# Low passes of the packed products on two halves of the array, four heads at a time

## The diff under test

For each pair of heads (even, odd) the two high passes stay as they are. The low pass no longer multiplies the stacked low part of the packed values: the even head's runs on rows 0 to 63 alone, the odd head's on rows 64 to 127, with the odd head's high packed values copied there into `pp_odd`. The low part of w1 is kept for the head's own half only. A fill makes four heads in one go, where it made two; `packed_products` likewise. The order of the 32-row pieces in `g_raw` follows.

```diff
+        w1_lo_heads = sb("w1_lo_heads", [P, PAIRS, FG], F32R, scope=in_moe)
+        pp_odd = sb("pp_odd", [P, PAIRS, P], F32R, scope=in_moe)
...
             def split_heads(g, Q):
-                cols = slice(Q * 4 * FG, (Q + 1) * 4 * FG)
-                split_w1(g, Q, w1_hi[:, cols], w1_lo[:, cols])
+                heads = slice(4 * Q, 4 * Q + 4)
+                src = stage1[:].rearrange("p (h f) -> p h f", h=H)
+                wait_apart(pool, stage1_in, g * 32 + 32)
+                nc.gpsimd.tensor_copy(by_head_hi[:, heads, :], src[:, heads, :]).then_inc(w1_ready, 1)
+                pool.wait_ge(w1_ready, g * 4 + (2 * Q + 1 - 4))
+                for odd in range(2):
+                    rows, own = slice(odd * HALF, (odd + 1) * HALF), slice(4 * Q + odd, 4 * Q + 4, 2)
+                    done = nc.gpsimd.tensor_tensor(w1_lo_heads[rows, 2 * Q:2 * Q + 2, :], src[rows, own, :],
+                                                   by_head_hi[rows, own, :].bitcast(F32), ALU.subtract)
+                done.then_inc(w1_ready, 1)
+                pool.wait_ge(w1_ready, g * 4 + (2 * Q + 2 - 4))
...
             def hi_of_packed(b):
+                copy(pp_odd[HALF:P, :, b * NPACK:(b + 1) * NPACK],
+                     ppT[b % 2][HALF:P, :].rearrange("d (i o n) -> d i o n", o=2, n=NPACK)[:, :, 1, :])
...
-            def packed_products(g, Q, part):
...
-                for hq in range(2):
-                    h, dst = 4 * Q + 2 * part + hq, bank(GB + part)[:, hq * FG:(hq + 1) * FG]
-                    mm(dst, pp_parts[:, h, :], by_head_hi[:, h, :], True, False)
-                    last = mm(dst, pp_parts[:, h, :], by_head_lo[:, h, :], False, True)
+            def four_heads(Q):
                 for hq in range(2):
+                    pair, cols = 2 * Q + hq, slice(hq * FG, (hq + 1) * FG)
+                    dsts = [bank(GB + odd)[:, cols] for odd in range(2)]
+                    for odd in range(2):
+                        mm(dsts[odd], pp_parts[:, 2 * pair + odd, :], by_head_hi[:, 2 * pair + odd, :], True, False)
+                    mm(dsts[0], pp_parts[0:HALF, 2 * pair, :], w1_lo_heads[0:HALF, pair, :], False, True)
+                    last = mm(dsts[1], pp_odd[HALF:P, pair, :], w1_lo_heads[HALF:P, pair, :], False, True)
+                return last
...
             def group_of_seven(g, par):
...
-                        if t == t0 and n < 2 and ahead:
-                            fill(g + 1, 2 + n)
-                        if t == t0 and n >= 2 and ahead >= 2:
-                            fill(g + 2, n - 2)
+                        if t == t0 and n == 0 and ahead:
+                            fill(g + 1, 1)
+                        if t == t0 and n == 2 and ahead >= 2:
+                            fill(g + 2, 0)
```

More of the change, by code:

```diff
@@ L80, in attention_moe_mlp @@
         w1_hi = sb("w1_hi", [P, H * FG], F32R)
+        in_moe = ExitStack()
+        w1_lo_heads = sb("w1_lo_heads", [P, PAIRS, FG], F32R, scope=in_moe)
+        pp_odd = sb("pp_odd", [P, PAIRS, P], F32R, scope=in_moe)
+        in_moe.close()
         w1_lo = sb("w1_lo", [P, H * FG], F32R)
@@ L180, in raw_blocks @@
             return raw_of[par][:, b, :, :].rearrange("p u (f n) -> p (u f) n", f=FC)
-        by_head_hi, by_head_lo = (w[:].rearrange("p (h f) -> p h f", h=H) for w in (w1_hi, w1_lo))
+        by_head_hi = w1_hi[:].rearrange("p (h f) -> p h f", h=H)
         in_hi, in_lo = ([w[:, par * KT * FG:(par + 1) * KT * FG].rearrange("p (t f) -> p t f", t=KT)
@@ L329, in splits_until, with fills_until @@
             return g * B + (b + 1 - SEVEN * B)
-        def fills_until(g, j):
-            return g * 4 + (j + 1 - SEVEN * 4)
+        def fills_until(g, Q):
+            return g * QUADS + (Q + 1 - SEVEN * QUADS)
         def hidden_count(g, b, f):
@@ L462, in shifted @@
             part, hq, b = 1 - n // (2 * B), n // B % 2, n % B
-            dst = g_raw[(2 * part + hq) * NPACK:(2 * part + hq + 1) * NPACK, b, Q, :]
+            dst = g_raw[(2 * hq + part) * NPACK:(2 * hq + part + 1) * NPACK, b, Q, :]
             return dst, bank(GB + part)[b * NPACK:(b + 1) * NPACK, hq * FG:(hq + 1) * FG]
@@ L768, in heads_after_fill @@
             def heads_after_fill(g, Q):
-                pool.wait_ge(fill_full, fills_until(g - 1, 2 * Q + 1))
+                pool.wait_ge(fill_full, fills_until(g - 1, Q))
                 split_heads(g, Q)
@@ L798, in group_of_seven @@
                     else:
-                        pool.wait_ge(fill_full, fills_until(g + 1, 3))
+                        pool.wait_ge(fill_full, fills_until(g + 1, 1))
                         split_in(g + 2, par)
@@ L1119, in shift_fill @@
             def shift_fill(g, par, j):
-                act.wait_ge(fill_full, fills_until(g, j))
+                act.wait_ge(fill_full, fills_until(g, j // 2))
                 if j == 0 and not (isinstance(g, int) and g <= SEVEN + 1):
@@ L1126, in shift_fill @@
                 for hq in range(2):
-                    rows = slice((2 * part + hq) * NPACK, (2 * part + hq + 1) * NPACK)
+                    rows = slice((2 * hq + part) * NPACK, (2 * hq + part + 1) * NPACK)
                     for b in range(B):
@@ L1789, in three_passes, with packed_products @@
                 return last
-            def packed_products(g, Q, part):
[L1793 to L1798, removed]
-                for hq in range(2):
-                    h, dst = 4 * Q + 2 * part + hq, bank(GB + part)[:, hq * FG:(hq + 1) * FG]
-                    mm(dst, pp_parts[:, h, :], by_head_hi[:, h, :], True, False)
-                    last = mm(dst, pp_parts[:, h, :], by_head_lo[:, h, :], False, True)
-                if part == 1:
-                    last.then_inc(g_full, 1)
+            def four_heads(Q):
+                for hq in range(2):
+                    pair, cols = 2 * Q + hq, slice(hq * FG, (hq + 1) * FG)
[5 more added lines that the diff above has]
+                return last
+            def packed_products(g, Q):
+                pe.wait_ge(w1_ready, g * 4 + (2 * Q + 2 - 4))
+                if isinstance(g, int) and g == 1 and Q == 0:
+                    pe.wait_ge(first_split, 4)
+                else:
+                    pe.wait_ge(g_raw_ready, g * 2 * QUADS + (2 * Q - 2 * QUADS))
+                four_heads(Q).then_inc(g_full, 1)
             def first_products(Q, late):
@@ L2035, in last_of_attention @@
                 if t == 5:
-                    packed_products(1, 0, 0)
-                    packed_products(1, 0, 1)
+                    packed_products(1, 0)
             outputs(0, 0, 0, last_of_attention)
@@ L2047, in _ @@
             turn_logits()
-            packed_products(1, 1, 0)
             hidden(0, 1, 1, 0, weights(0, 1, 1, 0), (a_hi, a_lo))
-            packed_products(1, 1, 1)
+            packed_products(1, 1)
             hidden(0, 1, 1, 1, weights(0, 1, 1, 1), (a_hi, a_lo))
@@ L2069, in expert_group @@
                     hidden(g, u, 0, 1, weights(par, u, 0, 1), (a_hi, a_lo))
-                    packed_products(g + 1, u, 0)
                     hidden(g, u, 1, 0, weights(par, u, 1, 0), (a_hi, a_lo))
-                    packed_products(g + 1, u, 1)
+                    packed_products(g + 1, u)
                     hidden(g, u, 1, 1, weights(par, u, 1, 1), (a_hi, a_lo))
@@ L2101, in unit_of_seven, with fill @@
                 product(C12B, GS4, a22)
[L2104 to L2108, removed]
-                for hq in range(2):
[L2110 to L2113, removed]
+            def fill(g, Q):
+                pe.wait_ge(w1_ready, g * 4 + (2 * Q + 2 - 4))
+                pe.wait_ge(g_raw_ready, g * 4 + (2 * Q - 4))
+                four_heads(Q).then_inc(fill_full, 1)
             def group_of_seven(g, par):
@@ L2142, in eight_to_seven @@
                     hidden(g, u, 1, 0, weights(par, u, 1, 0), (a_hi, a_lo))
-                    if u == 0:
-                        fill(SEVEN, 1)
                     hidden(g, u, 1, 1, weights(par, u, 1, 1), (a_hi, a_lo))
@@ L2149, in behind @@
                     def behind(t):
-                        if u == 0 and t in (1, 3):
-                            fill(SEVEN, 2 + t // 2)
+                        if u == 0 and t == 3:
+                            fill(SEVEN, 1)
                         if u == 1 and t == 4:
                             unit_of_seven(SEVEN, 0)
-                        if u == 1 and t in (5, 6):
-                            fill(SEVEN + 1, t - 5)
+                        if u == 1 and t == 5:
+                            fill(SEVEN + 1, 0)
                     outputs(g, par, u, behind)
```

## The computation

```python
def _attn_ref(q, k, v, p):                 # q, k, v: (4, 8, 576, 64), p: (4, 8, 32, 64)
    p_packed = sm_attn(p, k, v)            # (4, 8, 32, 64)
    return sm_attn(q, p_packed, p_packed)  # a @ p_packed, with a: (4, 8, 576, 32)

def _moe_ref(x, w_gate, w1, w2):           # x: (2304, 512), w1: (8, 512, 1024)
    ...
    for e in range(E):
        h = np.maximum(x @ w1[e], 0.0)     # x = a @ p_packed, head by head
        ye = h @ w2[e]
        out += P[:, e:e + 1] * ye
    ...
```

## The kernel as it stood

| | |
|---|---|
| median of 3 runs | 1706.32 us (1706.13 to 1706.38) |
| the profiled execution | 1705.04 us, span 1703.3 us |
| TensorE matmul busy | 1691.6 us, 99% of the span |
| TensorE weight load busy | 1492.1 us, 88% |
| VectorE busy | 1252.8 us, 74% |
| ScalarE busy | 734.1 us, 43% |
| GpSimd busy | 1251.1 us, 73% |
| chain of waits that ended last | TensorE 95%, GpSimd 2%, ScalarE 1%, VectorE 1% |
| granted TensorE clock | 1.00 over the run |

### Profiler output for the unedited kernel

The page is one execution under the profiler, slowest core; times in us unless marked ns, Lnnn a source line. Parts: engine busy times, 40 slices in busy tenths (PEclk is TensorE's granted clock), DMA queues, the critical chain, the costliest instruction groups (busy, mean ns, idle before and its releaser), DMA issues.

```text
span 1703.3 us, 28100 instructions
## 1 busy us (share of the span) xinstructions
PE 1691.6 (99%) x10353; PEld 1492.1 (88%) x10353; DVE 1252.8 (74%) x2269; ACT 734.1 (43%) x1666; POOL 1251.1 (73%) x1384
## 2 busy tenths in 40 slices
PE   9999999999999999999999999999999999999999
PEld 7888888888888888888888888888888999889997
DVE  4846645787778787778787878777887677766776
ACT  5644466444444444445444545454532222232222
POOL 1256669987888888778888887888877985399650
PEclk9999999999999999999999999999999999999999
DMA  9431111111111211121112111111100021121101
GB/s 279 122 85 38 39 49 26 38 38 50 38 37 38 62 39 38 39 49 38 38 40 61 38 38 49 39 38 38 50 26 25 26 63 50 38 92 40 62 26 56
DMA packets 78390, 88.32 MB, mean 52 GB/s; under 512 B 8368, under 2 KB 63664, under 8 KB 78256
## 3 DMA queue, kind: packets, MB, share of 16 engines
q1 hardware_dynamic: 78256, 86.54, 19.2%
HBM read 81.81 MB, written 4.72 MB: 51 GB/s over the span
## 4 chain that ended last, share of the span: by engine, by line
PE 95%; POOL 2%; ACT 1%; DVE 1%; DMA 0%; issue 0%; SPq 0%; POOLq 0%; DVEq 0%
PE PS L1652 93%; PE PS L1672 2%; ACT g_raw L892 1%; DMA stage<-moe_w_dram 0%; PE PS L1882 0%; POOL w_lo L643 0%; DVE acc L1353 0%; POOL span_late L732 0%; POOL w_hi L641 0%; POOL recombined L716 0%; POOL sums_of_a L724 0%; POOL w_lo L658 0%; DVE PS L1578 0%; DVE a_parts L1563 0%; DVE h_lo L1583 0%
## 5 line engine op out<-in xcount | busy, mean ns | idle before, releaser
L1652 PE MATMUL PS<-w_hi,h_hi 128*128 128x512 f32 x1440 | 565.8, 393 | 1.2 <-DVE h_lo L1583 0.6
L1652 PE MATMUL PS<-w_lo,h_hi 128*128 128x512 f32 x1440 | 563.5, 391 | 0.0
L1652 PE MATMUL PS<-w_hi,h_lo 128*128 128x512 f32 x1440 | 560.6, 389 | 0.0
L1358 DVE SCALAR_TENSOR_TENSOR acc<-PS,gate,acc 128x512 f32<-128x512 f32 x504 | 378.2, 751 | 182.1 <-PE PS L1652 182.1
L892 ACT ACTIVATE g_raw<-PS 32x256 f32<-32x256 f32 x992 | 372.0, 375 | 12.7 <-PE PS L1652 0.8
L1652 PEld LDWEIGHTS PS<-w_hi,h_lo 128*128 128x128 f32 x1440 | 270.4, 188 | 58.7
L1652 PEld LDWEIGHTS PS<-w_hi,h_hi 128*128 128x128 f32 x1440 | 270.8, 188 | 50.9 <-DVE h_lo L1583 1.1
L1652 PEld LDWEIGHTS PS<-w_lo,h_hi 128*128 128x128 f32 x1440 | 270.9, 188 | 45.9
L1108 ACT ACTIVATE h_hi<-PS 128x576 fp32r<-128x576 f32 x216 | 128.9, 649 | 303.4 <-DVE PS L1494 303.4
L1652 PE MATMUL PS<-a_parts,g_slots 128*128 128x288 f32 x1296 | 225.1, 295 | 0.1
L1652 PEld LDWEIGHTS PS<-a_parts,g_slots 128*128 128x128 f32 x1296 | 195.7, 188 | 9.6 <-POOL g_slots L764 0.5
(11 more groups left out here) (181 smaller groups left out, 2313.6 us busy)
## 6 DMA issues: line engine op xcount, KB each, us to landing
stage<-moe_w_dram SPq DMA_DIRECT2D x96, 512.0 KB, 4.8
stage<-moe_w_in_dram SPq DMA_DIRECT2D x32, 256.0 KB, 2.8
stage<-moe_w_out_dram SPq DMA_DIRECT2D x16, 512.0 KB, 3.6
k_raw<-k_dram SPq DMA_DIRECT2D x8, 512.0 KB, 6.7
q_raw<-q_dram SPq DMA_DIRECT2D x8, 512.0 KB, 5.6
v_raw<-v_dram SPq DMA_DIRECT2D x8, 512.0 KB, 6.6
out_dram<-acc SPq DMA_DIRECT2D x16, 256.0 KB, 3.5
p_twice<-p_dram SPq DMA_DIRECT2D x8, 64.0 KB, 4.3
```

The source lines that it names most:

```text
L1358: return nc.vector.scalar_tensor_tensor(out=dst, in0=y, scalar=share, in1=dst, op0=ALU.mult, op1=ALU.add)
L1652: return nc.tensor.matmul(dst, lhsT, rhs, start=start, stop=stop)
```

## On the chip

The kernel now needs 2.1% more time.

The changed kernel takes 1740.78 us (median of 4 runs, 1739.51 to 1742.77), against 1706.28 us for the kernel before beside it: ratio 1.0206, 95% interval 1.0194 to 1.0218, 34.5 us slower. The granted clock is 1.00 in both profiled executions, whose span went from 1703.3 to 1739.5 us, 36.2 us more.

The account below looks back on a forecast made before the run. The prediction took TensorE to bound the kernel where the change acts. Switching rows was to cost 22 us, less 7 us from overlap: 15 us more, 1720 us, between 1700 and 1732.

Parts of the forecast that it names:

- TensorE bounds the kernel where the change acts: In the fills: TensorE carries 95% of the chain of waits, so the fills' cost, 58 us in all, counts one for one.
- I take 0.09 us for each way, 0.18 us a pair: Array going from 128 rows to 64 and back in each pair's low passes: a cost of 22 us in all.
- the way back: From 64 rows to 128, read at 77.36 in the trace before: the start comes 0.08 us late.
- the way in: From 128 rows to 64, read at 77.13 in the trace before: first half-array matmul 0.10 us late, weights not loaded ahead.
- the second low pass starts 0.064 us after the first: Low passes of a pair: 0.064 us between starts instead of 0.1175, gaining 0.05 us a pair, 7 us in all.
- 22 - 7 = 15 us: Whole kernel: switching cost of 22 us less overlap gain of 7 us, 15 us more.
- The fills' new places cost nothing: Fills of four heads: ScalarE has emptied both banks well before the next fill, and GpSimd is released no later.
- The strongest way to the other side: Switch waits belong to 32-column weights, not 64 rows, and pairs overlap: 7 us less, 1699.5 us; faster by over 0.2%: 0.25.

## Looking back

### Why the prediction was right in direction and too small

The main cause of the measured outcome: each pair of low passes takes TensorE from 128 rows to 64 and back, and a round trip costs 0.38 us by the trace and by the times (0.40 us by the ratios), while the two halves working at once save one matmul of 0.1175 us. 124 pairs x (0.38 to 0.40 - 0.1175) = 33 to 35 us; 34.5 us were measured. With both low passes on all 128 rows and everything else as changed, the kernel took 1707.74 us (1.0009 of before). With the same matmuls in an order that visits the half array 62 times in place of 124, it took 1717.25 us.

- That TensorE bounds the kernel where the change acts, so that what the fills cost goes into the end one for one: right. The growth of one fill in the trace, 0.54 us x 62 = 33.5 us, is nearly the whole difference, and TensorE's idle time grew by 2.6 us only, in single waits.
- "I take 0.09 us for each way, 0.18 us a pair": this is the step that failed, a term too small by more than half. It was 0.19 to 0.20 us each way. A change shows two parts in the starts. The first start after it comes 0.09 us late (0.21 us after the one before, with 0.1175 us as the pace). The second start comes 0.10 us late again (0.22 us between the first and the second low passes where the low passes stand together), and there the first weights were loaded with nothing ahead. That the first part is the last matmul finishing and the second the open weight load is a reading of these starts; no run parts the two. Both parts stood in the trace before for the way back, where half-array matmuls in attention give way to 128 rows again: 0.08 us, and 0.11 us over two further starts, but the sum took only the first.
- For the way in the prediction read a place where the matmuls in the half array had 32 columns of weights and 8 streamed ones, and took one part there too. The trace before has a nearer place, which it overlooked, where transposes on 128 rows are followed by half-array matmuls with 128 columns of weights:

```profile
23.04 0.49 PE L1672 MATMUL PS<-ident,q_raw 128*128 128x128 f32 x3
23.25 0.27 PE L1672 MATMUL PS<-ident,q_raw 128*128 128x128 f32 x1
...
23.46 0.38 PE L1652 MATMUL PS<-ppT,acc 64*128 64x128 f32 x2
...
23.67 0.39 PE L1652 MATMUL PS<-ppT,acc 64*128 64x128 f32 x4
```

The transposes start every 0.11 us (three in 0.49 us, one lasts 0.27; the line at 23.25 is the last of them). The first half-array matmuls come 0.20 us after it, and the next ones 0.21 us later where 0.11 us is the pace: 0.10 us late each time, near the two parts above. (The first gap may hold another wait, since the profile puts 0.17 us of idle time of the weight load down to issue; the second has none.)
- That the second low pass starts 0.064 us after the first, with 0.05 us gained: the gain was too small as well. Both start at once, and without the second low pass the kernel took 1739.63 us, the same within the intervals. Put on the same half, it cost 12 to 14 us more (1754.89 us). Nearly the full 0.1175 us a pair is gained, some 12 to 14 us in all where 7 were counted. The 0.064 us was a mean, 2.06 us over 32 records. In the lines above such matmuls start in twos, 0.01 us apart, and four of them lie within 0.12 us: two every 0.11 us. The mean hid that the second of two cost nothing there either. (The records do not name the half that each one used.)
- Together: 22 - 7 = 15 us were forecast (16 without the rounding), and 124 x (0.38 to 0.40 - 0.12) = 33 to 35 us came. The two errors partly cancel, and the time fell 9 us above the range.
- "The fills' new places cost nothing": right to within 0.2%, by the run with the low passes on 128 rows, whose interval reaches from 0.9999 to 1.0018.
- The strongest way to the other side, that the waits belong to narrow weights and not to the 64 rows, fell: here the weights have 128 columns, and the waits are there. The lines at 23.46 and 23.67 already had them with 128 columns.

The Trainium skill, TensorEngine Tiling (Array Packing), section Tiling Modes, says that changing the tiling mode, and not merely the tile, drains TensorE, and that different tiles can load weights and multiply in parallel. The trace agrees with both: 0.09 us over the pace to the first start after a change, and two low passes and their weight loads with one start. What a change costs, 0.38 to 0.40 us there and back, and that no weights are loaded ahead across it, is shown by the runs.

### What to carry to other kernels

Half-array matmuls should pay only when enough of them stand together. Here a visit costs about 0.4 us and each overlapped pair saves 0.1175 us, so by these numbers, an estimate, four pairs in a row would be needed for a gain; the changed kernel had one, two in a row still lost 0.6%, and no run had more. Look in the trace for a weight load that begins with its own matmul instead of with the one before it, measure two starts past it, not one, and count how often the program would go there. Take the starts one by one: a mean over a row of records hides which of them start together.

### What the runs showed of the hardware that was not expected

- Going from 128 rows to 64 and back costs more than three matmuls of 256 columns (0.38 to 0.40 us against 0.1175 us each), and TensorE is recorded as busy all through it (99% in both kernels), so busy time does not show the loss.
- The first matmul after a change has 0.38 us in the records in place of 0.28, which looks like half the rate. It isn't: the next one in the half array has 0.28, and one more in line costs 0.10 to 0.12 us.
